# A masked attention, a routed layer and a two-matrix network in one program: the sums, the first and last heads, and the last step

## What was changed

- **The sums.** `sums` gets a second value for each row, set once to 1e-9 by a memset ahead of DVE's first instructions; the exponential's row sum goes to the first. `reciprocals` adds over the pair with a tensor_reduce in place of the tensor_scalar that added 1e-9.
- **First heads.** Head 0's q_low is copied by ACT from SBUF to SBUF (`first_low_queries`), and SP issues no transfer for it. The third scores go to `s_ps[2]` (banks 4 and 5, where no transposes lie yet), so that they wait for no exponential. The orders on PE and ACT change with it: scores 0, 1, 2, then the cluster scores of head 1 and operands of head 2; exponentials 0 and 1 before the copy of head 1's cluster scores, exponential 2 right behind it. `nmax` has three columns.
- **Last heads.** Group 0 of head 15 is turned back into bank 7 (`last_back`) and normalised from there; `prob_values` of group 1 waits for the copy of bank 6 alone, and stands ahead of `outputs_back`. Of `sum_logits`, the six reduces move to steps 4 and 5 of head 14, and the last three to step 5 of head 15; the routing constants move from behind head 15 into its step 2.
- **First item.** `hidden(0)` takes its first half's eight matmuls with the high part of `x_t` first and waits for the low part only then; `cast_high(3)` moves behind `evac_ht` of item 0.
- **Last step.** Step 47 is done in halves of 256 columns, in banks 7 and 5, with half-size instructions on every engine, in an interleaved order (`last_steps`), and `LAST_DOWNS` goes tile by tile, steps 14 and 15 in turn.

```diff
-LAST_DOWNS = ((14, (0, 1, 2)), (15, (0,)), (14, (3,)), (15, (1, 2, 3)))
+LAST = GROUPS * 16 - 1
+HALF_BANKS = (7, 5)
+LAST_DOWNS = tuple((f, (t,)) for t in range(GROUP) for f in (14, 15))
...
-    sums = place("sums", [P, 2, QT], F32, small)
+    sums = place("sums", [P, 2, QT, 2], F32, small)
...
-        s_ps = [ps[:, 2 * u:2 * u + 2, 0:GW] for u in range(2)]
+        s_ps = [ps[:, 2 * u:2 * u + 2, 0:GW] for u in range(3)]
+        last_back = ps[:, 7, 0:HALF * BACK].rearrange("p (c d) -> p c d", c=HALF)
...
# SP
-                sp.dma_start(qk_t[D:, u, A1:A1 + QT, :].bitcast(F32), low[0:D]).then_inc(q_low, 16)
+                if h > 0:
+                    sp.dma_start(qk_t[D:, u, A1:A1 + QT, :].bitcast(F32), low[0:D]).then_inc(q_low, 16)
...
# ACT
+            def first_low_queries():
+                act.wait_ge(low_done, 2)
+                act.activation(qk_t[D:, 0, A1:A1 + QT, :].rearrange("p t n -> p (t n)"),
+                               qk_t[0:D, 0, B2:B2 + QT, :].rearrange("p t n -> p (t n)").bitcast(F32), ACT.Copy).then_inc(q_low, 16)
...
+            first_low_queries()
             copy_cluster_scores(0)
...
             expo(0, 0, 0)
+            expo(0, 1, 0)
             copy_cluster_scores(1)
-            expo(0, 1, 0)
+            expo(0, 2, 0, 2)
             copy_whole(2, 0, 6)
-            expo(0, 2, 0)
...
+                if first:
+                    cast_high(3)
...
+            def last_steps():
+                square(LAST - 1)
+                square_half(0)
+                high(LAST - 1)
+                high_half(0)
+                square_half(1)
+                high_half(1)
...
# DVE
+            dve.memset(sums[:], 1e-9)
             dve.memset(onehot[:], 0.0)
...
-                dve.tensor_scalar(rsum[:, 0, :], sums[:, u, :], 1e-9, None, ALU.add).then_inc(rsum_done, 1)
+                dve.tensor_reduce(rsum[:, 0, :], sums[:, u], AX.X, ALU.add).then_inc(rsum_done, 1)
...
+                    if s in (4, 5) and ahead == 1:
+                        sum_logits(range((s - 4) * HALF, (s - 3) * HALF), 0, H, s == 5)
                     if s == 2 and ahead == 0:
-                        sum_logits(range(QT), 0)
-                    if s == 3 and ahead == 0:
+                        routing_constants()
                         dve.wait_ge(norm_done, 2 * h)
                         sum_logits(range(HALF, QT), 1, H - 1)
-                    if s == 4 and ahead == 0:
+                    if s == 5 and ahead == 0:
                         dve.wait_ge(norm_done, 2 * h + 1)
                         sum_logits(range(HALF), 1)
...
+            def last_steps():
+                clamp_gelu(LAST - 1)
+                clamp_half(0)
+                add_gelu(LAST - 1)
+                add_half(0)
+                clamp_half(1)
+                low_gelu(LAST - 1)
+                low_half(0)
+                add_half(1)
+                low_half(1)
...
# PE
-                if pair == 0 and not (first and s == 0):
+                if isinstance(h, int) and h == BH - 1 and g == 1:
+                    pe.wait_ge(ot_done, 2 * h + 1)
+                elif pair == 0 and not (first and s == 0):
                     pe.wait_ge(norm_done, 2 * h + g)
...
-                        outputs_back(2 * h, h, u, first)
+                        if ahead == 0:
+                            prob_values(h, s - 1, u, first)
+                        outputs_back(2 * h, h, u, first, back_ps if ahead else last_back)
...
             scores(0, 1, 0, True)
+            scores(0, 2, 0, True)
             cluster_scores(1, 1)
             operands(2, 0, 1, 0, None, bank=6)
-            scores(0, 2, 0, True)
             scores(0, 3, 0, True)
...
-                pe.wait_ge(xtl_done, i + 1)
-                if not first:
+                if first:
+                    pe.wait_ge(xth_done, 1)
+                else:
+                    pe.wait_ge(xtl_done, i + 1)
                     pe.wait_ge(relu_done, 2 * i)
...
+                if n == LAST:
+                    for a in range(2):
+                        c = slice(a * BANK // 2, (a + 1) * BANK // 2)
+                        for k in range(KC):
+                            for j, (x, b) in enumerate(((0, 0), (0, 1), (1, 0))):
+                                last = mm(ps[:, HALF_BANKS[a], 0:BANK // 2], wi[:, x, k, f * P:(f + 1) * P], y_ts[g % 2][:, b, k, c],
+                                          start=(k == 0 and j == 0), stop=(k == KC - 1 and j == 2))
+                        last.then_inc(up_half, 1)
+                    return
...
-                pe.wait_ge(gl_done, n + 1)
+                if n < LAST:
+                    pe.wait_ge(gl_done, n + 1)
+                else:
+                    pe.wait_ge(gl_half, tiles[0] // 2 + 1)
```

More of the change, by code:

```diff
@@ L755, in square_and_high, with high @@
                     .then_inc(sq_done, 1)
+            def high(n):
                 act.wait_ge(g_done, n + 1)
@@ L761, in square_and_high, with square_half, high_half @@
                 act.activation(g_t[:, n % 2, 0, :], ps[:, UP_BANKS[n % 2], :], ACT.Copy).then_inc(gh_done, 1)
+            def square_half(a):
+                c = slice(a * BANK // 2, (a + 1) * BANK // 2)
+                act.wait_ge(over_half, 2 * (a + 1))
+                act.activation(ps[:, HALF_BANKS[a], 0:BANK // 2], g_a[:, LAST % 2, c], ACT.Square, bias=half[:], scale=0.5)\
+                    .then_inc(sq_half, 1)
+            def high_half(a):
+                c = slice(a * BANK // 2, (a + 1) * BANK // 2)
+                act.wait_ge(g_half, a + 1)
+                act.wait_ge(f2_done, LAST - 1 - (LAST - 2) // FC2)
+                act.activation(g_t[:, LAST % 2, 0, c], ps[:, HALF_BANKS[a], 0:BANK // 2], ACT.Copy).then_inc(gh_half, 1)
+            def square_and_high(n):
+                square(n)
+                high(n)
+            def last_steps():
[5 more added lines that the diff above has]
+                high_half(1)
             def outputs(g):
@@ L894, in normalise, with routing_constants, sum_logits @@
                     width = part.stop - part.start
-                    last = dve.tensor_tensor(dst, back_ps[:, :, part],
+                    last = dve.tensor_tensor(dst, rows[:, :, part],
                                              rsum[:, 1, c].unsqueeze(2).broadcast_to([P, HALF, width]), ALU.mult)
                 last.then_inc(norm_done, 1)
-            def sum_logits(tiles, b, heads=H):
+            def routing_constants():
+                dve.memset(table_f[:], 0.0)
+                dve.tensor_copy(token_hl[:, 0], token_no).then_inc(token_split, 1)
+                dve.wait_ge(token_split, 1)
+                dve.tensor_tensor(token_hl[:, 1], token_no, token_hl[:, 0], ALU.subtract)
+                dve.tensor_copy(slot_b[:], slot_no).then_inc(token_split, 1)
+            def sum_logits(tiles, b, heads=H, signal=True):
                 dve.wait_ge(spread_done, SPREAD if b else BH)
@@ L924, in attend @@
                     if s == 4:
-                        normalise(h, 0, ahead < 2, first)
+                        normalise(h, 0, ahead < 2, first, back_ps if ahead else last_back)
                     if s == 5 and ahead >= 2:
@@ L952, in _ @@
             for c in range(3):
-                rowmax(0, c)
+                rowmax(0, c, c)
             highest_score(1)
@@ L1235, in scores @@
                         pe.wait_ge(moved, 16 * (h + 1))
-                if not (first and c < 2):
+                if first and c == 2:
+                    pe.wait_ge(low_done, 4)
+                elif not (first and c < 2):
                     pe.wait_ge(exp_done, QT * h + c - 1)
@@ L1239, in scores @@
                     keys = slice(a * HALF, (a + 1) * HALF)
-                    o = ps[:, 2 * (c % 2) + a, 0:GW]
+                    o = s_ps[2 if first and c == 2 else c % 2][:, a]
                     b1 = qk_t[:, u, B1:B1 + QT, :][:, keys, :].rearrange("p t n -> p (t n)")
@@ L1275, in prob_values, with outputs_back @@
                 last.then_inc(pv_done, 1)
-            def outputs_back(n, h, u, first=False):
+            def outputs_back(n, h, u, first=False, rows=back_ps):
                 pe.wait_ge(ot_done, n + 1)
@@ L1284, in outputs_back @@
                 for c in range(HALF):
-                    last = mm(back_ps[:, c, :], o_t[:, c * P:(c + 1) * P],
+                    last = mm(rows[:, c, :], o_t[:, c * P:(c + 1) * P],
                               back_w[:, u, :], start=True, stop=True)
@@ L1312, in attend @@
                         cluster_rows(h + 2)
-                    if s > 0:
+                    if s > 0 and (ahead or s != 4):
                         prob_values(h, s - 1, u, first)
-                    elif not first:
+                    elif s == 0 and not first:
                         prob_values(h - 1, QT - 1, un, False)
@@ L1425, in hidden @@
                         item_xt(1, 1, 0, False)
-                    for k in range(KC):
```

(8 more changed lines are left out.)

68 lines of the change are left out of this document (51 added, 17 removed).

## What the kernel has to compute

```python
# 1. attention, B=2, H=8, S=768, D=64; a query sees the keys of its own cluster (16 clusters)
mask = q_assign[:, :, :, None] == k_assign[:, :, None, :]
scores = np.where(mask, scale * (q @ k.T), -1e9)
attn = np.exp(scores - scores.max(-1))
attn = attn / (attn.sum(-1) + 1e-9)
x = attn @ v                                   # (1536, 512)
# 2. routed layer, 8 experts: each token goes to one
h = relu(x[mask] @ w1[e]); out[mask] = gate_w * eom * (h @ w2[e])
# 3. network, d_ff = 2048
h = x @ w_in
g = np.where(h >= 1, h, np.where(h <= -1, 0.0, (h + 1) ** 2 / 4))
return g @ w_out
```

## Baseline

| | us |
|---|---|
| runs (3) | 828.63 to 830.1, median 829.05 |
| the profiled execution | 828.37 |
| its span, first to last instruction | 826.6 |
| PE busy | 791.2 (96%) |
| DVE busy | 458.2 (55%) |
| ACT busy | 373.0 (45%) |
| POOL busy | 329.3 (40%) |
| mean granted TensorE clock | 0.987 of full speed |

### Its profile

How to read it: one execution, slowest core, us unless ns; L and a number is a source line. 1 busy time by engine, 2 the same in 40 slices (tenths; PEclk the granted TensorE clock), 3 DMA queues, 4 the chain that set the end, 5 groups by cost and what they waited for, 6 DMA issues and landing times.

```text
span 826.6 us, 13386 instructions
## 1 busy us (share of the span) xinstructions
PE 791.2 (96%) x4270; PEld 666.3 (81%) x4271; DVE 458.2 (55%) x802; ACT 373.0 (45%) x723; POOL 329.3 (40%) x321
## 2 busy tenths in 40 slices
PE   7999999999999839999999999999999999999995
PEld 4898889888898727888888888888888888888884
DVE  5899898889899865221221221334455444554442
ACT  3788878888788644222222322312222322332222
POOL 2345653455433029678766766665000100010001
PEclk9999999999999969999999999999999999999999
DMA  7675667537442157699669769584000100010001
GB/s 158 155 198 139 142 145 162 129 82 174 92 87 63 45 163 273 233 342 373 212 233 359 223 238 364 207 268 140 1 1 0 52 1 0 1 52 1 0 1 51
DMA packets 69494, 114.90 MB, mean 139 GB/s; under 512 B 30288, under 2 KB 33872, under 8 KB 68432
## 3 DMA queue, kind: packets, MB, share of 16 engines
q1 hardware_dynamic: 53648, 70.36, 30.3%
q0 software_dynamic: 15808, 44.04, 16.2%
HBM read 92.37 MB, written 6.29 MB: 119 GB/s over the span
## 4 chain that ended last, share of the span: by engine, by line
PE 89%; DVE 4%; ACT 3%; DMA 2%; issue 1%; POOL 0%; POOLq 0%; SPq 0%; DVEq 0%; ACTq 0%
PE ps L1462 16%; PE ps L1505 15%; PE ps L1429 13%; PE ps L1449 13%; PE ps L1257 7%; PE ps L1273 5%; PE ps L1271 4%; PE ps L1243 4%; PE ps L1244 3%; PE ps L1285 3%; PE ps L1439 2%; DVE p_t L920 1%; PE ps L1207 1%; PE ps L1186 1%; PE ps L1407 1%
## 5 line engine op out<-in xcount | busy, mean ns | idle before, releaser
L406 POOL TENSOR_TENSOR weights<-raw_w,weights 128x2048 fp32r<-128x2048 f32 x34 | 157.1, 4624 | 48.8 <-DMA weights<-in_moe_w 35.5
L1505 PE MATMUL ps<-weights,g_t 128*128 128x512 f32 x576 | 141.1, 394 | 0.8 <-DVE g_t L1122 0.8
L1462 PE MATMUL ps<-y_t,weights 128*128 128x512 f32 x576 | 139.6, 391 | 0.0
L1505 PEld LDWEIGHTS ps<-weights,g_t 128*128 128x128 f32 x576 | 107.3, 188 | 25.3 <-DVE g_t L1122 2.0
L1462 PEld LDWEIGHTS ps<-y_t,weights 128*128 128x128 f32 x576 | 108.0, 188 | 24.0 <-POOL weights L406 0.2
L1429 PE MATMUL ps<-weights,x_t 128*128 x456 | 111.5, 401 | 1.7 <-DVE x_t L1088 1.7
L920 DVE TENSOR_TENSOR p_t<-ps,p_t 128x384 fp32r<-128x384 f32 x192 | 97.7, 550 | 22.0 <-ACT p_t L618 21.2
L1449 PE MATMUL ps<-weights,h_t 128*128 x456 | 109.3, 395 | 0.0
L558 POOL DMA_INDIRECT out<-y_sb,order_u x12 | 11.7, 979 | 237.2 <-ACT y_sb L770 235.3
L618 ACT ACTIVATE p_t<-ps 128x384 fp32r<-128x384 f32 x192 | 83.9, 490 | 43.4 <-PE ps L1257 42.8
L1429 PEld LDWEIGHTS ps<-weights,x_t 128*128 128x128 f32 x456 | 85.5, 191 | 20.2 <-issue 2.3
(11 more groups left out here) (181 smaller groups left out, 1018.9 us busy)
## 6 DMA issues: line engine op xcount, KB each, us to landing
raw_w<-in_moe_w SPq DMA_DIRECT2D x32, 1024.0 KB, 5.7
weights<-in_moe_w POOLq DMA_DIRECT2D x28, 1024.0 KB, 9.5
qk_t<-qk_t SPq DMA_DIRECT2D x48, 192.0 KB, 3.2
qk_t<-qk_t SPq DMA_DIRECT2D x16, 384.0 KB, 4.0
raw_w<-in_moe_w_in SPq DMA_DIRECT2D x4, 1024.0 KB, 5.8
weights<-in_moe_w_in POOLq DMA_DIRECT2D x4, 1024.0 KB, 8.4
raw_w<-in_moe_w_out SPq DMA_DIRECT2D x4, 1024.0 KB, 8.8
weights<-in_moe_w_out POOLq DMA_DIRECT2D x4, 1024.0 KB, 12.4
```

The source lines that it names most:

```text
L406: pool.tensor_tensor(weights[:, unit % 2, 1, c * CHUNK:(c + 1) * CHUNK], low_chunk(unit, c), high_chunk(unit, c).bitcast(F32), ALU.subtrac ...
L1462: last = mm(ps[:, UP_BANKS[n % 2], :], wi[:, a, k, f * P:(f + 1) * P], y_ts[g % 2][:, b, k, :], start=(k == 0 and j == 0), stop=(k == KC - ...
L1505: last = mm(ps[:, t, :], g_t[:, n % 2, a, t * P:(t + 1) * P], wo[:, b, f, :], start=(f == 0 and j == 0), stop=(f == FC2 - 1 and j == 2))
```

## On the chip

| | before | after |
|---|---|---|
| median of 5 runs each, same chip (us) | 829.93 (828.63 to 830.1) | 819.27 (818.17 to 820.84) |
| profiled execution, span (us) | 828.37, 826.6 | 819.32, 817.6 |
| PE busy, DVE busy (us) | 791.2, 458.2 | 789.2, 451.1 |

What follows compares the result with a forecast made beforehand. The prediction took TensorE to bound the kernel (89% of the chain), so only PE's waits or needless work give time back. Terms 4.1 + 1.45 + 1.8 + 0.6 + 1.45 = 9.4 us off gave 819.6 us, range 818.6 to 822.3.

Steps and rivals of the forecast that it cites:

- Part 1: Sums in all heads: a tensor_reduce would not wait for POOL as the tensor_scalar did in eight heads; 4.1 us gained.
- Part 2: First and second head: earlier keys' transfer and reordered scores and exponentials bring the chain forward; 1.45 us gained.
- halves 1.1 and 0.4: Start of the first heads: scores start 1.1 us earlier by the transfer; the reordering adds 0.4 us.
- 0.05 us of the memset: Start of DVE's work: the memset of sums ahead of the centroids' chain was counted as 0.05 us lost.
- PE's warming queue: Before the first scores: nine warming matmuls from 14.20, lasting 2.10 us, would be next late; scores at about 16.15.
- rival of an unchanged start: First heads: the keys' transfer comes no earlier, so 1.45 us less is gained, 821.1 us; chance 0.1.
- Part 3: Last head: PE's wait on shared bank 6 goes and reduces move away, so step 5's transposes start 1.8 us earlier.
- Part 4: Routed layer's first item: matmuls needing only ACT's high part start 0.79 us earlier; 0.6 us gained (0.3 to 0.8).
- Part 5: Final network's last step: halves of 256 columns and tile-by-tile downs; 1.45 us gained, a stall of 0.44 us left.
- POOL keeping up: Tail: tiles end about 1.37 us apart, so POOL's scatters, 1.27 us apart before, keep pace; last scatter at 819.4.
- rival of unhidden weight loads: Last step: short matmuls cost as much as long ones, 2.5 us more in the tail, 822.1 us; chance 0.09.
- slower rival: Sums: the reduce waits for both POOL pieces, 2.52 us instead of 1.23 in eight heads, 834 us; chance 0.02.

Runs made afterwards that it cites:

- the run alone: The kernel before with only the pair sums (memset, and tensor_reduce in place of tensor_scalar): 824.61 us, ratio 0.9951.
- the tensor_tensor run: The changed kernel with each pair of sums added by a tensor_tensor instead of the tensor_reduce: 823.57 us, ratio 0.9939 to the kernel before.
- first-item experiment: The changed kernel with the first item's old wait for both parts of x_t and old matmul order, moved cast kept: 820.03 us, ratio 0.9889 to the kernel before.
- the second run: The changed kernel profiled and measured once more, with nothing changed: 818.33 us in one run.
- order experiment: The changed kernel with the halves kept, but the last downs ordered 14 tiles 0-2, 15 tiles 0-1, 14 tile 3, 15 tiles 2-3: 819.17 us.
- last_wait: The changed kernel with head 15's group 0 in bank 6 again and prob_values behind its normalisation: 821.39 us in one run.
- item_off: The kernel of the first-item experiment: the changed kernel with the first item's old wait and matmul order: 820.03 us.
- warm_early: The changed kernel with 8, 11 and 22 warming matmuls in PE's idle routing stretches, the last 22 ahead of the table wait: 818.25 us, ratio 0.9874 to before.

## Review

### Why the prediction was right, and where it wasn't

- **Part 1 right.** Forecast 4.1 (8 x 0.51), measured 4.15 by the medians of the run alone; from head 0 to head 14 the traces give 4.40 alone and 4.37 in the whole, so a wait cost nearer 0.55 us than the 0.51 of the periods. The reduce took 0.155 us, not 0.17, in all sixteen heads. The reasoning by the nearest row (the reciprocal's 0.19 us beside POOL) gave the right answer; the tensor_tensor run shows that not every small SBUF instruction would have.
- **Part 2 right.** Forecast 1.45, measured 1.42. Its halves 1.1 and 0.4 were 1.07 and 0.51 in the count from the cluster scores, 1.58 in all; 0.16 of that is hidden in the 1.42, because this execution's cluster scores began 0.16 later. The 0.05 us of the memset can't be told from such differences. PE's warming queue was next late, as said: scores at 16.12 against 16.15. The last transfer left at 12.61, 0.2 later than worked out, without effect. Cmax came at 21.76 (21.65). The rival of an unchanged start is out.
- **Part 3 right.** 1.8 forecast, 1.82 measured, 1.27 of it the wait of PE; the 0.55 for the moved reduces and constants is a remainder, not tried alone. The 0.24 us that PE waits for p_t behind step 5 was not foreseen; it lies in the measured sum.
- **Part 4 right in the mechanism, not seen in the comparison.** The start moved by 0.79 as forecast, and over all the traces the item gained about 0.8 (0.58 to 0.79 in the first-item experiment), at the upper end of the 0.3 to 0.8 and above the 0.6 taken. What failed is the step "if the rise moves with the start, the gain is 0.79; if it comes when it did ... 0.42": the rise of the clock did neither. It moved by 6.5 us (314.0 to 307.5) where the start moved by 8.47, and in the second run by 8.9. Between the two profiled executions the gain was -0.10, with the second run 1.1: the range was too narrow for a comparison of single executions, whose own scatter there is over 1 us.
- **Part 5 right.** 1.45 forecast, 1.43 measured: short matmuls 0.1196 (0.12; the straight line between the two rows, given there as 0.14, comes to 0.149), a stall of 0.30 (0.44), DVE's last copy at once behind PE. What I gave as POOL keeping up held; the order experiment shows that it binds as soon as the tiles come closer together. The rival of unhidden weight loads (0.21 to 0.226 each) is refuted by the 0.1196.
- **The total.** 9.4 were summed, 9.05 came between the profiled executions; the missing 0.6 of the item was partly made good by the 0.26 more in the heads. The median stood at 819.27 against 819.6. With the item at 0.6 to 0.8 the measured terms sum to 9.7 to 9.9. That the total came so close is in part luck: the kernel before was measured at 829.93 beside the changed one, 0.88 above the 829.05 from which the forecast counted, and the medians differ by 10.66. On the other chips the kernel before had medians of 828.67 to 829.01, and 819.27 lies 9.4 to 9.7 below these.
- **The slower rival** (a reduce that waits for both pieces) is out: no reduce waited at all.

### What to carry to other kernels

A tiny DVE instruction on SBUF data that meets GpSimd's work can cost as much as the GpSimd instruction; look for one line with two durations in the groups by line, and try another form of it (here a reduce over a pair) before moving GpSimd's work. When a step's end is split to shorten the chain, the gain is in the halves' earlier values; the order of what consumes them must be checked against the queue that ends the kernel, here four scatters 1.27 us apart. And before paying for a full clock, follow the chain one step past the slow stretch: here a weight transfer stood ready to take most or all of the 3 us.

### What the runs showed of the hardware

- The granted clock's rise in the first item differs by 2.5 us between two executions of one program (5.8 and 3.3 us behind the first matmul, twelve matmuls in 5.48 and in 4.52 us), and its fall ahead of the item by 2.3 us (290.4 and 288.1 us), with the same work around both.
- Three of the fourteen profiled executions (last_wait, item_off and warm_early), whose code is the changed kernel's up to there, began slower: four matmuls of the cluster scores took 1.65 us instead of 0.97, and the six transposes behind them 1.48 instead of 0.82, and the third transposes came at 29.05 to 30.49 instead of 27.71. These lengths fit half clock, but the granted clock of the same microseconds is shown as 1.00, as in this row of the first-item experiment (columns as above):

```profile
10.00:11.00 1.00, 1.00 (x5) 0.90 (x4) 0.00 (x0) 0.28 (x1) 0.00 (x0) 1.00 0.96 187
```

  So the clock column seems to miss a stretch there; the matmuls' own lengths are the better witness. That they ran at the low level isn't shown by a row of the clock, and the cause stays open. Against the 27.71 it is 1.3 to 2.8 us.
- 256 columns with as many weight loads as 512 take 0.1196 us a matmul against 0.226 to 0.227.
